# Clustered attention: the cluster stage of the next pair moved into the idle context banks, and the small tasks of a pair spread over more steps

### What does this kernel compute?

```
# attention, 2 batches x 8 heads, 768 tokens, head size 64, 16 centroids a head
q_assign = argmax(normalize(q) @ normalize(centroids).T, -1)
k_assign = argmax(normalize(k) @ normalize(centroids).T, -1)
mask = q_assign[:, :, :, None] == k_assign[:, :, None, :]
scores = where(mask, q @ k.T / sqrt(64), -1e9)
attn = exp(scores - max(scores)); attn /= sum(attn) + 1e-9
x = (attn @ v)                          # to 1536 tokens x 512
# two layers, 512 -> 2048 -> 512
h = x @ w_in;  x = softplus(h) @ w_out
h = x @ m_in;  out = (P(h) / (Q(h) + 1e-6)) @ m_out
```

### What was edited?

- The cluster stage goes from `bank_t` to the two `bank_o` banks, each at a time when the values do not use it: centroid scores in step 0, turned back in step 1 (both `bank_o[:, 1]`), one-hots turned in step 7 (`bank_o[:, 0]`). The values wait for `cl_masked` or `cl_read` before they take the bank back.
- VectorE reads the turned centroid scores in the bank; ScalarE's second copy (`copy_back`) is gone. The first maximum is found in steps 2, 3, 5 and 6.
- The one-hots are turned two tiles at a time, 3 transposes for 6. `clT` becomes 128 partitions x 384 for 64 x 768, with even and odd tiles in different rows, and the mask rows are placed by 4 DMAs a head for 2, so 9 DMAs a head for 7.
- ScalarE makes the high parts in steps 4 (q) and 6 (k) for both in step 3; VectorE makes q's low part in two halves in steps 7 and 8, for one piece in step 5; GpSimd makes k's low part in step 6 after that step's scaling, for step 5 before it. The weight pieces go from steps 1, 2 (ScalarE) and 2, 3 (GpSimd) to 2 and 8.
- ScalarE and VectorE copy the turned halves ahead of their other tasks in odd steps, and last in even steps; contexts are drained one step earlier.

```diff
-PLACED = 16 * 7
+PLACED = 16 * 9
@@ SyncE, place(h, g)
                 sp.wait_ge(cl_masked, g + 1)
                 for i, op in enumerate((q_op, k_op)):
-                    row = (2 * i + h) * C
-                    sp.dma_start(op[D:D + C, h, 1].bitcast(F32), clT[row:row + C].bitcast(F32)).then_inc(placed[h], 16)
+                    tokens = op[D:D + C, h, 1].bitcast(F32).rearrange("r (m o n) -> r m o n", o=2, n=P)
+                    for odd in range(2):
+                        row = (4 * odd + 2 * i + h) * C
+                        sp.dma_start(tokens[:, :, odd], clT[row:row + C].bitcast(F32).rearrange(
+                            "r (m n) -> r m n", n=P)).then_inc(placed[h], 16)
@@ GpSimd, att_step
+                scale_probs(g, t)
                 if ahead and t == 2:
                     set_centroids(g + 2)
-                if ahead and t == 5:
+                if ahead and t == 6:
                     low_k(g + 1)
-                if t in (2, 3):
-                    low_of_piece(2 * g + t - 2, t - 2)
-                scale_probs(g, t)
+                if t in (2, 8):
+                    low_of_piece(2 * g + t // 8, t // 8)
@@ ScalarE
-                act.activation(cl_sc[:], bank_t[:, 0, 0:HALF], ACT.Copy).then_inc(cl_copied, 1)
-            def copy_back(g):
...
+                act.activation(cl_sc[:], bank_o[:, 1, 0:HALF], ACT.Copy).then_inc(cl_copied, 1)
...
-                act.activation(clT[:].rearrange("p (i n) -> p i n", i=2), bank_t[0:4 * C, :, 0:HALF], ACT.Identity,
+                act.activation(clT[:], bank_o[:, 0, 0:HALF], ACT.Identity,
@@ ScalarE, att_step
+                odd = t % 2 == 1
+                if odd and not (first and t < LAG):
+                    copy_turned(g, t - LAG)
+                exps(g, t)
+                if ahead and t == 0:
                     copy_scores(g + 1)
+                if t in (2, 8):
+                    high_piece(2 * g + t // 8, t // 8, g + 1)
+                if not first and t in (3, 9):
+                    context_hi(g - 1, t // 9)
+                if ahead and t == 4:
+                    high_q(g + 1)
+                if ahead and t == 6:
+                    high_k(g + 1)
+                if ahead and t == 7:
                     mask_rows(g + 1)
+                if not odd and not (first and t < LAG):
                     copy_turned(g, t - LAG)
@@ VectorE, att_step
-            scores = cl_sc[:].rearrange("p (n c) -> p n c", c=C)
+            scores = bank_o[:, 1, 0:HALF].rearrange("p (n c) -> p n c", c=C)
...
+                if odd and not (first and t < LAG):
                     copy_turned(g, t - LAG)
                 if late:
                     inverse(g, t - 1)
-                if not first and t in (5, 11):
-                    context_lo(g - 1, t // 11)
-                if ahead and t == LOW:
-                    low_q(g + 1)
+                if ahead and t == 2:
+                    find_cluster(g + 1, 0)
+                if ahead and t == 3:
+                    find_cluster(g + 1, 1)
+                if ahead and t == 5:
+                    find_cluster(g + 1, 2)
+                if ahead and t == 6:
+                    find_cluster(g + 1, 3)
+                if not first and t in (4, 10):
+                    context_lo(g - 1, t // 10)
+                if ahead and t in (7, 8):
+                    low_q(g + 1, t - 7)
+                if not odd and not (first and t < LAG):
+                    copy_turned(g, t - LAG)
@@ TensorE, turn_clusters
-                for t in range(QT):
-                    to = bank_t[0:4 * C, t // 3, (t % 3) * P:(t % 3 + 1) * P]
...
+                for m in range(QT // 2):
+                    one = cl_one[:, 8 * m:8 * m + 8, :].rearrange("p n c -> p (n c)")
+                    last = pe.transpose(bank_o[:, 0, m * P:(m + 1) * P], one, ident[:])
@@ TensorE, values(g, h, part), at part 0
+                    if h == 0 and ahead:
+                        pe.wait_ge(cl_masked, g + 2)
+                    if h == 1 and ahead:
+                        pe.wait_ge(cl_read, g + 3)
@@ TensorE, att_step
-                if ahead and t == 2:
-                    if not first:
-                        pe.wait_ge(turn_copied[0], TILES * g + t - LAG)
-                    cluster_scores(g + 1)
-                if ahead and t == 3:
...
+                if ahead and t == 0:
+                    cluster_scores(g + 1)
+                if ahead and t == 1:
+                    turn_scores(g + 1)
+                if ahead and t == 7:
+                    turn_clusters(g + 1)
                 if not (first and t < LAG) and t - LAG < (TILES if scoring else 0):
-                    if ahead and t == 2:
-                        pe.wait_ge(cl_copied, g + 2)
-                    if ahead and t == 3:
-                        pe.wait_ge(cl_there, g + 2)
-                    if ahead and t == TC:
-                        pe.wait_ge(cl_masked, g + 2)
                     turn(g, t - LAG)
```

More of the change, by code:

```diff
@@ L24 @@
 VFIRST = 10
-LOW = 5
-TC = 6
 LAG = 3
@@ L87, in clustered_attention_and_two_mlps @@
         rank = sb(att, "rank", [P, C])
-        clT = sb(att, "clT", [4 * C, S], F32R)
-        mask_scale = sb(att, "mask_scale", [4 * C, 1])
-        mask_bias = sb(att, "mask_bias", [4 * C, 1])
+        clT = sb(att, "clT", [P, HALF], F32R)
+        mask_scale = sb(att, "mask_scale", [P, 1])
+        mask_bias = sb(att, "mask_bias", [P, 1])
         cen_sb = sb(att, "cen_sb", [P, D])
@@ L309, in _ @@
             then(pool.memset(cen_op[:], 0.0))
[L310 to L313, removed]
+            for row in range(0, P, 4 * C):
+                then(pool.memset(mask_scale[row:row + 2 * C, :], BIG))
+                then(pool.memset(mask_scale[row + 2 * C:row + 4 * C, :], 1.0))
+                then(pool.memset(mask_bias[row:row + 2 * C, :], -BIG))
+                then(pool.memset(mask_bias[row + 2 * C:row + 4 * C, :], 0.0))
             pool.sem_inc(consts_made, 1)
@@ L368, in _ @@
                     att_step(g, t, ahead=g < PAIRS - 1)
-            pool.wait_ge(ctx_lo, 4 * PAIRS)
+            pool.wait_ge(ctx_lo, 4 * PAIRS + 4)
             with pool.Fori(0, FT // NSTAGE) as r:
@@ L424, in _, with high_q @@
             act.activation(cen_s[:, 1:2], cen_s[:, 7:8], ACT.Exp, scale=0.5).then_inc(cen_root, 1)
-            def high_parts(g):
+            def high_q(g):
                 act.wait_ge(raw_loaded, 32 * (g + 1))
@@ L431, in high_parts, with high_k @@
                 act.activation(q_hi[:], raw_q[:], ACT.Copy, scale=SCALE).then_inc(split_hi, 1)
+            def high_k(g):
+                act.wait_ge(raw_loaded, 32 * (g + 1))
                 act.activation(k_hi[:], raw_k[:], ACT.Copy).then_inc(split_hi, 1)
@@ L436, in copy_scores @@
                 if not isinstance(g, int) or g > 0:
-                    act.wait_ge(cl_read, g)
-                act.activation(cl_sc[:], bank_t[:, 0, 0:HALF], ACT.Copy).then_inc(cl_copied, 1)
-            def copy_back(g):
-                act.wait_ge(cl_back, g + 1)
-                act.activation(cl_sc[:], bank_t[:, 0, 0:HALF], ACT.Copy).then_inc(cl_there, 1)
+                    act.wait_ge(cl_back, g)
+                act.activation(cl_sc[:], bank_o[:, 1, 0:HALF], ACT.Copy).then_inc(cl_copied, 1)
             def high_piece(i, slot, landed):
@@ L483, in context_hi, with att_step @@
                                    ACT.Copy).then_inc(ctx_hi, 1)
-            def att_step(g, t, first=False, scores=True, ahead=True):
-                if ahead and t == 2:
-                    copy_scores(g + 1)
-                if ahead and t == 3:
-                    copy_back(g + 1)
-                if ahead and t == TC:
+            def att_step(g, t, first=False, ahead=True):
+                odd = t % 2 == 1
[3 more added lines that the diff above has]
+                if ahead and t == 0:
+                    copy_scores(g + 1)
+                if t in (2, 8):
[7 more added lines that the diff above has]
+                if ahead and t == 7:
                     mask_rows(g + 1)
[L493 to L496, removed]
+                if not odd and not (first and t < LAG):
                     copy_turned(g, t - LAG)
[L498 to L503, removed]
-                if ahead and t == 3:
-                    high_parts(g + 1)
-            high_parts(0)
+            high_q(0)
+            high_k(0)
             act.wait_ge(consts_made, 1)
             copy_scores(0)
-            copy_back(0)
             mask_rows(0)
@@ L611, in then @@
                 dve.wait_ge(cen_chain, n_cen[0])
+            dve.sem_inc(ctx_lo, 4)
             dve.wait_ge(cen_root, 1)
@@ L627, in _, with low_q @@
             dve.tensor_copy(cen_op[D:P, :, 1, :], turned_cen[:, :, 1, :]).then_inc(cen_placed, 1)
[L629 to L635, removed]
+            def low_q(g, part):
+                if part == 0:
+                    dve.wait_ge(split_hi, 2 * g + 1)
+                    if not isinstance(g, int) or g > 0:
```

(75 more changed lines are left out.)

1 line of the change is left out of this document (removed).

### What did one profiled run look like?

One profiled execution on the slowest core, in us unless ns is written; L12 is line 12 of the kernel. 1 busy time (PEld: TensorE's weight loads), 2 busy tenths in 40 slices (PEclk: granted clock), 3 DMA queues, 4 the chain that ended last, 5 costly groups with the idle time before them and its releaser, 6 DMA issues.

```text
span 865.7 us, 13910 instructions
## 1 busy us (share of the span) xinstructions
PE 791.0 (91%) x4369; PEld 668.0 (77%) x4369; DVE 622.9 (72%) x1111; ACT 483.5 (56%) x973; POOL 336.4 (39%) x348
## 2 busy tenths in 40 slices
PE   3898798798899999999999999989989998998996
PEld 1665565565566899999999999968878877887884
DVE  2778778778877663433433455599999999999997
ACT  2776676676676433433433433556666665666663
POOL 1544544534544680000000156754444444444442
PEclk9999999999999999999999999999999999999999
DMA  7457266275271230000000044300010000000000
GB/s 184 90 150 175 59 161 153 61 180 132 66 161 59 61 110 1 2 1 1 0 0 0 25 133 126 82 1 1 0 38 1 2 0 36 0 0 36 0 0 36
DMA packets 24466, 50.27 MB, mean 58 GB/s; under 512 B 3952, under 2 KB 6000, under 8 KB 24432
## 3 DMA queue, kind: packets, MB, share of 16 engines
q1 hardware_dynamic: 24432, 49.86, 22.6%
HBM read 26.25 MB, written 3.15 MB: 34 GB/s over the span
## 4 chain that ended last, share of the span: by engine, by line
PE 49%; DVE 35%; issue 11%; ACT 3%; DVEq 1%; DMA 0%; ACTq 0%; SPq 0%; POOL 0%
PE bank_s L1018 16%; PE bank_t L992 8%; PE bank_o L992 8%; DVE g_hi L812 7%; PE bank_o L923 6%; PE bank_t L909 5%; PE bank_s L896 5%; DVE el_q L805 5%; DVE el_q L793 5%; DVE el_q L809 5%; DVE el_q L802 4%; DVE neg_max L661 3%; DVE g_lo L814 2%; DVE q_lo L634 2%; PE bank_t L866 1%
## 5 line engine op out<-in xcount | busy, mean ns | idle before, releaser
L335 POOL TENSOR_SCALAR probs<-probs,row_inv 128x768 f32<-128x768 f32 x96 | 87.5, 912 | 147.4 <-DVE row_inv L674 146.9
L401 POOL TENSOR_TENSOR el_u<-el_u,el_h 128x384 f32<-128x384 f32 x64 | 67.1, 1048 | 151.0 <-ACT el_w L571 151.0
L909 PEld LDWEIGHTS bank_t<-ident,probs 128*128 128x128 f32 x576 | 64.4, 142 | 53.6 <-issue 30.7
L1018 PE MATMUL bank_s<-wout_hi,g_hi 128*128 128x512 f32 x192 | 82.4, 429 | 24.0 <-DVE g_lo L814 16.9
L463 ACT ACTIVATE probs<-bank_s,neg_max 128x768 f32<-128x768 f32 x96 | 86.2, 898 | 30.3 <-DVE neg_max L661 29.1
L661 DVE TENSOR_REDUCE neg_max<-bank_s 128x1 f32<-128x768 f32 x96 | 91.2, 950 | 13.9 <-PE bank_s L896 11.2
L909 PE MATMUL bank_t<-ident,probs 128*128 128x128 f32 x576 | 83.3, 281 | 18.9 <-ACT probsT L474 13.5
L896 PE MATMUL bank_s<-k_op,q_op 80*128 80x384 f32 (+1 forms) x384 | 94.3, 369 | 4.8 <-DMA k_op<-clT 3.9
L381 POOL TENSOR_TENSOR win_lo<-stage,win_hi 128x512 fp32r<-128x512 f32 x16 | 21.3, 1331 | 191.9 <-DVE win_hi L759 191.9
L681 DVE COPY probsT<-bank_t 128x384 f32<-128x384 f32 x96 | 52.9, 551 | 53.0 <-PE bank_t L909 52.8
L1018 PE MATMUL bank_s<-g_hi,wout_hi 128*128 128x384 f32 x256 | 86.0, 336 | 0.0
(11 more groups left out here) (108 smaller groups left out, 1841.2 us busy)
## 6 DMA issues: line engine op xcount, KB each, us to landing
stage<-in_w SPq DMA_DIRECT2D x32, 256.0 KB, 4.1
stage<-in_m SPq DMA_DIRECT2D x32, 256.0 KB, 2.7
q_op<-q_hi SPq DMA_DIRECT2D x16, 384.0 KB, 4.0
k_op<-k_hi SPq DMA_DIRECT2D x32, 192.0 KB, 4.4
raw_q<-in_qT SPq DMA_DIRECT2D x8, 384.0 KB, 3.2
raw_k<-in_kT SPq DMA_DIRECT2D x8, 384.0 KB, 3.9
v_sb<-in_v SPq DMA_DIRECT2D x16, 192.0 KB, 2.6
q_op<-q_lo SPq DMA_DIRECT2D x16, 192.0 KB, 4.2
```

The source lines that it names most:

```text
L335: pool.tensor_scalar(probs[:, t % 4], probs[:, t % 4], row_inv[:, t % 4:t % 4 + 1], 1.0, ALU.mult, ALU.mult).then_inc(normed, 1)
L401: pool.tensor_tensor(u, u, h2, ALU.mult).then_inc(r_num, 1)
L909: last = pe.transpose(bank_t[:, i, j * P:(j + 1) * P], probs[:, t % 4, k:k + P], ident[:])
L1018: last = pe.matmul(to, l, r, start=(f == 0 and n == 0), stop=(f == FT - 1 and n == 2))
```

### What were the times without the change?

| | |
|---|---|
| time, median of 3 runs | 869.69 us (869.35 to 870.59) |
| the profiled execution: its time / its span | 867.5 us / 865.7 us |
| PE busy | 791.0 us (91%) |
| DVE busy | 622.9 us (72%) |
| ACT busy | 483.5 us (56%) |
| POOL busy | 336.4 us (39%) |
| TensorE clock granted (PEclk) | 9 tenths or more in every slice |

### Did it help?

New time over old: 1.0314, so slower.

| | before | after |
|---|---|---|
| time, median of 4 runs | 869.52 us (869.08 to 870.59) | 896.75 us (896.30 to 898.11) |
| the profiled execution: time / span | 867.5 / 865.7 us | 896.9 / 895.1 us |
| mean granted TensorE clock | 0.996 | 0.973 |

The ratio is 1.0314, with a 95% interval of 1.0296 to 1.0332: the change makes the kernel 27 us slower. The forecast was 864 us, with a range of 848 to 874 us.

A forecast was written before the change was run, and what follows sets the result against it. TensorE was taken to bound the attention: 5.2 us a pair gained less a 3.8 us wait leaves 1.4, about 10 us for seven pairs; less 1.8 us at the start and 2 to 3 us for loads and placings, 864 us, range 848 to 874.

The forecast's parts named there:

- What bounds the attention: Attention: TensorE sets the pace; cluster stage and its `bank_t` waits cost 7.0 us a pair, of which 5.2 could go.
- The wait for the placing: Each pair's start: placing takes 12.6 us against 8.8 us for four clean steps, so TensorE waits about 3.8 us.
- the price of a wait of 4 us: Each pair's start: the 3.8 us wait was subtracted at its length from 5.2 us, leaving 1.4 us a pair.
- way to the slow side: Attention: DMAs land after 4 us, queued loads stop ScalarE in step 4; pair 34.3 us, kernel 876 us; slower 0.22.
- The split in halves: VectorE, q's low part: splitting it keeps VectorE from holding one step up; counted within the 5.2 us a pair.

### Why was the prediction wrong?

**The main cause.** The change splits q and k so late in a pair that the DMAs which place the next pair's operands land behind the moment at which TensorE wants them. TensorE waited 4.0 us at a pair's start (32.5 us in 8 waits in all, 3.9 us in one before). In the pair read above, the granted clock was then 0.52 over the next 6.8 us, so that the first step (step 0) took 6.76 us in place of 2.97; in six steady pairs it took 6.1 us in the mean, at 0.52 to 0.69. With the splits alone moved late in the kernel before, it went from 868.6 to 919.7 us. With the splits of the changed kernel moved back to their old steps, and q's low part in one piece as before, it took 857.2 us and not 896.8.

**What bounds the attention: right, but half in size.** The prediction said that TensorE sets the pace, and that the cluster stage with its waits costs 7.0 us of a pair's 33.5 us, of which 5.2 us could go. The four steps that held it gave back 5.8 us, less 1.0 us of the same products, now in steps 0 and 1: 4.8 us. But other steps took up part of it. With the late splits undone, a pair took 31.2 us, and mostly 30.4 us when the splits of q and k were also kept out of each other's way: 2.3 to 3.1 us a pair gained, for 5.2 hoped for.

**The wait for the placing: right, and nearly right in size.** It said that the placing would end 12.6 us after step 8's scores, and that TensorE would wait 3.8 us. It was 14.0 us (151.54 to 165.53) and the wait 4.0 us. That the wait came out so near was luck, since two errors in it nearly cancelled: the placing began 4.5 us after these scores, not 2.7, and the four steps took 9.6 us without the wait, not 8.8. It named q's low part as what the placing waits for. k's was as late (it ended at 155.47, q's at 155.89 us), and with q's split alone moved early the kernel took 901.8 us.

**The step that failed: the price of a wait of 4 us.** The sum took a wait to cost its own length: 5.2 - 3.8 = 1.4 us a pair gained. But here TensorE came out of it at its lower clock, 1.2 GHz. In the stretch behind the wait the granted clock was 0.52, eight value products took 2.83 us for 1.51 and four score products 1.64 us for 0.94. The first step of a pair took 6.1 us in the mean, and 3.75 us in the kernel with the splits early and q's low part in one piece, where neither the wait nor the low clock was there. With the wait filled by transposes that nobody needs, the clock stayed at 1.00, the score products took 0.97 us, and the kernel took 885.1 us: at least 11.6 us of the 27 us are this, for TensorE then waited up to 2.0 us a pair for the raw q and k. The DMAs that ran beside the slow step are not the reason, since their share was the same in the filled run (0.92 against 0.94). The Trainium skill, page "TensorE: Matmul & The Clock Gate", part 1, says that an idle TensorE falls back to 1.2 GHz and that activity brings 2.4 GHz back. The stretches here agree: 0.52 behind the wait, 1.00 in the stretch after it.

**What the sum left out: tasks ahead of the copies.** In even steps ScalarE and VectorE now copy the turned halves last, behind a high part, a weight piece, a context or a low half, and TensorE waits for both copies in the odd step that follows. Steps 5 and 9 grew by 1.4 us a pair (step 1 grew by 0.2 us too, for the transposes of the centroid scores that moved there). For step 9 the runs show it: it took 2.2 us, 1.7 us with the splits early, which takes the low half out of step 8, and 1.37 us with the weight piece out of step 8 too. With ScalarE's copy alone moved ahead of these tasks the kernel took 890.1 us, 6.7 us less, but the gain came in steps 3 and 7: step 9 stayed at 2.2 us and waited 0.57 us for VectorE's copy.

**The balance.** For a pair the prediction had a gain of 1.4 us, and the pair read above a loss of 3.9 us. Of these 5.3 us the low clock in the first step is about 3.0 us (it took 6.76 us, and 3.75 us at full clock), steps 5 and 9 are 1.4 us, the wait in step 11 is 0.5 us more than the 3.8 us forecast (that step grew by 4.3 us), and the four steps of the cluster stage gave back 0.4 us less than the 5.2 us. This pair is one of the longest; over the six steady pairs the loss was 3.4 us in the mean, and the low clock 2.3 us of it. The prediction's way to the slow side, 876 us, had later landings and a held ScalarE but no clock, and so it stayed 21 us short.

**The split in halves.** The prediction counted q's low part in two halves as a gain for VectorE. No run here shows a gain from it, and beside k's low part on GpSimd it was a loss. With the splits early and both halves beside k's low part, they took 3.14 us, one piece 1.43 us, and the kernel 874.8 and 857.2 us. In the changed kernel itself the second half was held (1.94 us for 0.54), but the placing waited for k's low part as long anyway; one piece there gained nothing (901.2 us). The Trainium skill, page "SBUF — State Buffer", section "Who interferes with whom", says that a VectorE instruction with two SBUF inputs contends with a GpSimd instruction that reads SBUF for a shared port pair, that this is an exclusive lock, and that the order of issue decides which of the two is blocked. The traces agree: k's low part began 0.30 us before the held half, which ended 0.42 us after it; where VectorE's whole piece came first, GpSimd's took 2.52 us for 1.82. Row maxima, which VectorE reads from the score banks, took 0.93 to 0.96 us throughout.

**What stays open.** Why the kernel with q's low part whole in step 8 had a median 4 us above the changed kernel, when its fastest execution was only 0.4 us from it. And why the same wait at a pair's start was followed by a first step of 5.2 us in one pair and of 6.8 us in another.

### What carries over to other kernels?

Before moving a producer later, follow its product through the DMA queue to its reader, and write the slack in steps: here the placing took 9.5 us from the first issue to the start of the scores that wait for it, about four steps of the loop, and the product moved from step 5 to step 8. Price a wait of TensorE of some us at more than its length (here 4.0 us of waiting brought 2.3 us of low clock with it, in the mean), and look at the granted clock of the stretch behind it. Before cutting an elementwise instruction of VectorE in two, see what GpSimd runs beside it: a gap between two halves lets the other engine in.

### What did the runs show of the hardware?

- Added work made a kernel faster: 28 transposes in a wait of 4 us brought 896.8 us down to 885.1 us, since the granted clock stayed at 1.00 in place of 0.52.
- Behind a wait of 2.33 us, with early splits and halves, three transposes took 0.90 us, and the granted clock was 0.50 over the next 3 us; with q's low part whole the wait there was 1.04 us, they took 0.54 us, and the granted clock of the whole pair was 1.00. Steps 7 and 8 were 2.8 us shorter a pair, though VectorE's work in them was only 1.7 us shorter: the lower clock fits the rest, but no run takes it apart.
- The length of a wait alone did not decide the clock: with the splits early and apart (854.5 us), a wait of 1.7 us at the same place of two successive pairs was followed by a granted clock of 0.57 and score products of 1.63 us in one, and by 1.00 and 0.94 us in the other.
- Two DMAs more on the queue cost nothing measurable in a steady pair where the placing had time (33.5 us with 7 and with 9). Where it had none, 7 DMAs in place of 9, with pieces of 1536 bytes for 512, saved 1.3 us of issue and lost 0.8 us at the landing.
